# Softmax's sum moved to GpSimd, TensorE's first products fed from a constant, and one convolution tap moved between two steps

### Which function is being tuned?

```python
# a 7-tap causal convolution over the sequence, its taps a softmax per head; then two MLPs in a row
w = np.exp(weight - np.max(weight, axis=-1, keepdims=True))
w = w / (np.sum(w, axis=-1, keepdims=True) + 1e-09)          # (8 heads, 7 taps)
out = np.einsum('hk,bskhg->bshg', w, x_unf)                  # x: (2, 4096, 192), 6 zeros ahead of each sequence
x = out.reshape(8192, 192)
h = x @ w_in1;  x = (h * np.clip(h + 3.0, 0.0, 6.0) / 6.0) @ w_out1             # 192 -> 2048 -> 192
h = x @ w_in2;  x = np.where(h > 0, h, np.exp(np.minimum(h, 0.0)) - 1.0) @ w_out2
```

### What was edited?

Softmax's sum is formed on GpSimd by four additions and one of 1e-9, in place of a reduction and an addition on VectorE between its taps; the reciprocal stays on VectorE and comes behind the fifth of its seven taps, not the third. TensorE's first products take the program's constant zero (one column, repeated) as both operands, and VectorE's memset of conv_b and the wait on it go; the fourth of these products is as wide as the others. The fourth of tile 1's taps on TensorE moves from behind the third to between the second and the third term of group 0's first product.

```diff
-        sb("filler", [P, 320])
+        tap_sum = sb("tap_sum", [P, 2, 3])
+        sb("filler", [P, 312])
...
         @block.gpsimd
+            pool.wait_ge(tap_exp, 2)
+            pool.wait_ge(tap_chain, 1)
+            nc.gpsimd.tensor_tensor(tap_sum[:, :, 0:3], taps[:, :, 0:3], taps[:, :, 3:6], ALU.add).then_inc(sum_done, 1)
+            pool.wait_ge(sum_done, 1)
+            nc.gpsimd.tensor_tensor(tap_sum[:, :, 0:1], tap_sum[:, :, 0:1], tap_sum[:, :, 1:2], ALU.add).then_inc(sum_done, 1)
+            nc.gpsimd.tensor_tensor(tap_sum[:, :, 2:3], tap_sum[:, :, 2:3], taps[:, :, 6:7], ALU.add).then_inc(sum_done, 1)
+            pool.wait_ge(sum_done, 3)
+            nc.gpsimd.tensor_tensor(tap_sum[:, :, 0:1], tap_sum[:, :, 0:1], tap_sum[:, :, 2:3], ALU.add).then_inc(sum_done, 1)
+            pool.wait_ge(sum_done, 4)
+            nc.gpsimd.tensor_scalar(tap_stat[:, :, 1:2], tap_sum[:, :, 0:1], 1e-9, None, ALU.add).then_inc(sum_done, 1)
...
         @block.vector
-            nc.vector.memset(conv_b[:, 0:HALF], 0.0).then_inc(zero_set, 1)
...
             first_tap_a(0)
-            dve.wait_ge(tap_exp, 2)
-            nc.vector.tensor_reduce(tap_stat[:, :, 1:2], taps[:, :, :], AX.X, ALU.add).then_inc(tap_chain, 1)
-            first_tap_a(1)
+            for k in range(1, TAPS - 2):
+                first_tap_a(k)
+            dve.wait_ge(sum_done, 5)
+            nc.vector.reciprocal(tap_stat[:, :, 2:3], tap_stat[:, :, 1:2]).then_inc(tap_chain, 1)
+            for k in range(TAPS - 2, TAPS):
+                first_tap_a(k)
+
             dve.wait_ge(tap_chain, 2)
-            nc.vector.tensor_scalar(tap_stat[:, :, 1:2], tap_stat[:, :, 1:2], 1e-9, None, ALU.add).then_inc(tap_chain, 1)
-            first_tap_a(2)
-            dve.wait_ge(tap_chain, 3)
-            nc.vector.reciprocal(tap_stat[:, :, 2:3], tap_stat[:, :, 1:2]).then_inc(tap_chain, 1)
-            for k in range(3, TAPS):
-                first_tap_a(k)
-
-            dve.wait_ge(tap_chain, 4)
...
         @block.tensor
-            def conv_rest(window, banks, taken, ahead):
+            def conv_rest(window, banks, taken, ahead, first=0, whole=True):
...
-                for k in range(taken):
+                for k in range(first, taken):
                     pe.wait_ge(diag_ready, k + 1)
...
-                                              start=k == 0, stop=k == taken - 1)
-                mm.then_inc(conv_b_done, 1)
+                                              start=k == 0, stop=whole and k == taken - 1)
+                if whole:
+                    mm.then_inc(conv_b_done, 1)
 
             def first_start():
 
-                pe.wait_ge(zero_set, 1)
                 for c in range(2 * CPG):
-                    n = HALF if c < 3 else HALF // 2
-                    nc.tensor.matmul(bank(0, c % 2)[:, 0:n], conv_b[:, 0:P], conv_b[:, 0:n], start=True, stop=True)
+                    zeros = nc.const_aps.tensor(0.0, [P, HALF], F32)
+                    nc.tensor.matmul(bank(0, c % 2)[:, 0:HALF], nc.const_aps.tensor(0.0, [P, P], F32), zeros,
+                                     start=True, stop=True)
                 pe.wait_ge(x0b_loaded, 16)
                 conv_rest(xwin_b, (bank(1, 0), bank(1, 1)), TAPS, 0)
                 pe.wait_ge(x1b_loaded, 16)
-                conv_rest(xnext_b, (acc_a[0], acc_b[0]), PE_TAPS, HALF)
+                conv_rest(xnext_b, (acc_a[0], acc_b[0]), PE_TAPS - 1, HALF, whole=False)
                 pe.wait_ge(w_hi, 2)
                 pe.wait_ge(conv_hi, 1)
                 in_rests(0, 0, start=True)
                 split(pe, 0, 1)
                 in_rests(0, 1)
+                conv_rest(xnext_b, (acc_a[0], acc_b[0]), PE_TAPS, HALF, first=PE_TAPS - 1)
                 pe.wait_ge(in1_ready, 1)
                 in_rests(0, 2)
```

More of the change, by code:

```diff
@@ L126, in build @@
         x1b_loaded = sem("x1b_loaded")
-        zero_set = sem("zero_set")
         ident_set = sem("ident_set")
@@ L138, in build @@
         tap_exp = sem("tap_exp")
+        sum_done = sem("sum_done")
         three_set = sem("three_set")
@@ L371, in _ @@
             high_weights(0)
-            act.wait_ge(tap_chain, 4)
+            act.wait_ge(tap_chain, 2)
             act.wait_ge(conv_b_done, 1)
@@ L655, in _ @@
                                     ALU.mult).then_inc(tap_chain, 1)
-            dve.wait_ge(tap_chain, 5)
+            dve.wait_ge(tap_chain, 3)
             low_part(0, 1)
@@ L681, in _ @@
                                             ALU.mult).then_inc(tap_chain, 1)
-            dve.wait_ge(tap_chain, 6)
+            dve.wait_ge(tap_chain, 4)
             def pair(i, kind):
```

### What does the profiler show before the change?

The page is one execution under the profiler, slowest core; times in us unless marked ns, Lnnn a source line. Parts: engine busy times, 40 slices in busy tenths (PEclk is TensorE's granted clock), DMA queues, the critical chain, the costliest instruction groups (busy, mean ns, idle before and its releaser), DMA issues.

```text
span 1118.1 us, 24067 instructions
## 1 busy us (share of the span) xinstructions
PE 1112.9 (100%) x9732; PEld 918.2 (82%) x9732; DVE 899.7 (80%) x966; ACT 633.0 (57%) x688; POOL 40.4 (4%) x39
## 2 busy tenths in 40 slices
PE   9999999999999999999999999999999999999998
PEld 7888888888888888888888888888888888888886
DVE  8797887878888788787878878888787887876776
ACT  7765655556555554655555555465555655546544
POOL 4322000000000000000000000000000000000000
PEclk9999999999999999999999999999999999999999
DMA  4310010100101001010010100001000010000000
GB/s 164 109 64 3 1 34 0 33 0 0 33 0 33 0 0 33 0 33 0 0 33 0 33 0 3 31 0 33 0 26 7 0 33 0 9 5 11 6 2 29
DMA packets 10664, 22.35 MB, mean 20 GB/s; under 512 B 1424, under 2 KB 1552, under 8 KB 10640
## 3 DMA queue, kind: packets, MB, share of 16 engines
q1 hardware_dynamic: 10496, 21.99, 6.1%
q10 hardware_dynamic: 144, 0.01, 0.0%
HBM read 15.70 MB, written 6.29 MB: 20 GB/s over the span
## 4 chain that ended last, share of the span: by engine, by line
PE 100%; ACT 0%; DVE 0%; issue 0%
PE h_ps L754 31%; PE acc_a L768 31%; PE acc_b L776 21%; PE h_ps L761 16%; PE h_ps L930 0%; PE h_ps L789 0%; PE h_ps L940 0%; PE acc_a L930 0%; PE acc_a L849 0%; PE acc_a L823 0%; PE acc_b L831 0%; PE acc_b L825 0%; PE acc_b L843 0%; PE acc_a L830 0%; PE acc_a L824 0%; ACT out_a L478 0%
## 5 line engine op out<-in xcount | busy, mean ns | idle before, releaser
L359 ACT CAST g_hi<-hidden 128x1024 fp32r<-128x1024 f32 x254 | 267.5, 1053 | 351.1 <-DVE hidden L590 238.1
L611 DVE TENSOR_TENSOR g_lo<-hidden,g_hi 128x1024 fp32r<-128x1024 f32 x254 | 310.8, 1223 | 126.5 <-ACT g_hi L359 126.5
L754 PE MATMUL h_ps<-in_hi_a,win_hi_a 64*128 64x512 f32 x1012 | 390.6, 386 | 0.0
L768 PE MATMUL acc_a<-g_hi,wout_hi_a 64*128 64x512 f32 x1012 | 390.6, 386 | 0.0
L754 PE MATMUL h_ps<-in_lo_a,win_hi_a 64*128 64x512 f32 x1012 | 390.6, 386 | 0.0
L768 PE MATMUL acc_a<-g_hi,wout_lo_a 64*128 64x512 f32 x1012 | 390.6, 386 | 0.0
L754 PE MATMUL h_ps<-in_hi_a,win_lo_a 64*128 64x512 f32 x1012 | 390.6, 386 | 0.0
L776 PE MATMUL acc_b<-g_hi,wout_b 64*128 64x512 f32 x1012 | 350.3, 386 | 0.0
L768 PE MATMUL acc_a<-g_lo,wout_hi_a 64*128 64x512 f32 x1012 | 310.0, 386 | 0.0
L776 PE MATMUL acc_b<-g_lo,wout_b 64*128 64x512 f32 x1012 | 310.0, 386 | 0.0
L754 PEld LDWEIGHTS h_ps<-in_lo_a,win_hi_a 64*128 64x128 f32 x1012 | 186.2, 184 | 19.9
(11 more groups left out here) (119 smaller groups left out, 1217.6 us busy)
## 6 DMA issues: line engine op xcount, KB each, us to landing
xwin_a<-x_win SPq DMA_DIRECT2D x16, 259.0 KB, 2.7
raw_in<-w_in SPq DMA_DIRECT2D x8, 512.0 KB, 3.9
out_t<-out_a SPq DMA_DIRECT2D x16, 256.0 KB, 2.9
xwin_b<-x_win SPq DMA_DIRECT2D x14, 259.0 KB, 2.9
raw_out<-w_out SPq DMA_DIRECT2D x8, 384.0 KB, 3.6
out_t<-out_b SPq DMA_DIRECT2D x16, 128.0 KB, 2.2
xnext_b<-x_win SPq DMA_DIRECT2D x1, 259.0 KB, 4.8
xwin_b<-x_first SPq DMA_DIRECT2D x1, 131.0 KB, 2.6
```

Of the source, the lines that this page charges most:

```text
L359: nc.scalar.copy(g_hi[:, g % PARTS, :], hidden[:, g % 2, :]).then_inc(hi_ready, 1)
L611: nc.vector.tensor_tensor(g_lo[:, g % PARTS, :], hidden[:, g % 2, :], g_hi[:, g % PARTS, :].bitcast(F32), ALU.subtract).then_inc(lo_ready, 1)
L754: return nc.tensor.matmul(bank(g, c), w[HALVES[r], columns(g, c)], x[HALVES[r], :], start=start, stop=c == 0 and r == 1 and term == 2)
L768: return nc.tensor.matmul(acc_a[acc][:, :], w[HALVES[r], g * CPG + c, :], x[HALVES[r], g % PARTS, c * TOK:(c + 1) * TOK], start=g == 0 and ...
```

### What were the times without the change?

| | before |
|---|---|
| median of 3 runs | 1119.71 us (1119.39 to 1119.74) |
| the profiled execution's own time | 1119.91 us |
| span of the profiled execution | 1118.1 us |
| TensorE matmul busy | 1112.9 us (100%) |
| VectorE busy | 899.7 us (80%) |
| ScalarE busy | 633.0 us (57%) |
| GpSimd busy | 40.4 us (4%) |
| chain that ended last | PE 100%; ACT 0%; DVE 0% |

### What was expected?

TensorE was taken to bound the kernel from about 17 us on, so only its earlier start counted: 0.2 us off 1119.71, and a little scatter, gave 1119.5 us, range 1118.9 to 1120.1.

### Did it help?

New time over old: 1.0014, so close to no change.

| | before | after |
|---|---|---|
| median of 22 executions, in turn on the same chip | 1119.35 us | 1120.75 us |
| ratio, with its 95% interval | | 1.0014 [1.0007, 1.002] |
| range | 1118.62 to 1119.94 us | 1120.24 to 1121.48 us |
| the profiled execution's own time | 1119.91 us | 1120.47 us |
| span of the profiled execution | 1118.1 us | 1118.7 us |

The change makes the kernel slower by 0.07 to 0.2%. (One of the 22 executions after took 3660.69 us at a granted clock of 0.296; it is left out of the range and the ratio, and without it the median after is 1120.72 us.)

The account below looks back on a forecast made before the run.

Parts of the forecast that it names:

- GpSimd's five additions should be over before the fifth tap.: Softmax's sum in the opening: GpSimd, idle until 7.13 us, finishes its additions before VectorE's fifth tap; no time counted.
- The opening counts only by how much earlier TensorE's unbroken stream begins.: Whole kernel: TensorE bounds it from about 17 us, busy 1054.09 of 1058.00 us from 60 us on.
- About 0.2 us: First convolution: TensorE starts some 0.4 us earlier; slow steps cost twice as much, so about 0.2 us is saved.
- if the quick pace follows the first matmul at a fixed distance: First convolution on TensorE: condition under which its quicker steps come 0.4 us earlier, saving about 0.2 us.
- The tap chain is worth nothing: Opening, VectorE: two small operations leave its tap chain, which ended at 8.92 us and was not last; no gain.
- the moved fourth tap gains nothing by itself: TensorE: the moved tap is the same work, and TensorE had no wait where it is put; no gain.
- The other side: Opening: GpSimd additions of about 0.9 us each delay reciprocal and first full product half a microsecond, 1120.2 us; slower 0.02.

### Why was the prediction wrong, and what held?

The forecast was 1119.5 us, between 1118.9 and 1120.1 us: 0.2 us gained by an earlier start of TensorE, and nothing lost elsewhere. It came out at 1120.75 us, on the other side of the kernel before.

**The main cause.** The change made the kernel slower (1120.75 us for 1119.35, ratio 1.0014 [1.0007, 1.002]) because GpSimd has six more instruction records, five operations and a wait. GpSimd pauses at one place of its instruction stream: in the trace about 0.44 us lie between the end of its wait and its operation there, elsewhere 0.09 or less. In all eight traces that place lies behind the same number of its records, 68, and a transfer of 8192 bytes on an instruction queue follows 0.6 to 0.9 us after the delayed operation begins. Before, the pause stood ahead of a subtraction at 87.90 us, where VectorE was already first and lost nothing. With six records more it stands three subtractions earlier, at 74.42 us. That subtraction holds a VectorE operation up (1.66 us for 1.31), VectorE loses its 0.11 us of lead at the next meeting, and four of its min-adds (a minimum and an addition on the hidden layer, ahead of the operation that sets TensorE's next bank free) run into GpSimd's subtractions: 1.23 us at 77.98 us, 1.78 at 86.93, 1.23 at 96.44 and at 105.38, for 0.69. Behind the last three TensorE loses 1.70 us. (The medians are only 1.40 us apart; whether the earlier start gave back the rest, these runs can't resolve.) That it is the number of instructions is shown by two runs, one from either side: the kernel before with six idle memsets more on GpSimd has the same ratio of 1.0014 [1.0005, 1.0023]; the change with two idle memsets more has 0.9998 [0.9989, 1.0007].

The Trainium skill, "Runtime: NRT & Kernel Launch", section "Instruction fetch mechanics", says that crossing a 16 KiB block of instructions costs one step of the fetch queue and is mostly hidden. That the pause is such a crossing is not shown: it is inferred from the transfer that follows it, which moved 8192 bytes, half of such a block. If it is one, it was not hidden here, with 0.44 us for 0.09.

**"GpSimd's five additions should be over before the fifth tap."** They were, at 5.40 us, and the reciprocal ran at 7.33 us. The step that failed is the unspoken one behind it: that work on an idle engine costs nothing, if it is over in time. Its results were in time; its number of instructions was not free. The forecast had no term for this.

**"The opening counts only by how much earlier TensorE's unbroken stream begins."** This failed: it took the stream for unbroken from about 17 us on. In the kernel before it is, but by a lead of 0.11 us between two other engines near 79 us, which TensorE's busy time of 1054.09 of 1058.00 us from 60 us on does not show. The row to look at is the min-add's, in the kernel before and in the change (shortest, median, longest ns):

```profile
L588 DVE TENSOR_SCALAR hidden<-hidden x127: 685/694/696, 78.8 to 1103.8; 128x1024 f32<-128x1024 f32 x127
```

```profile
L600 DVE TENSOR_SCALAR hidden<-hidden x127: 685/694/1785, 78.0 to 1104.4; 128x1024 f32<-128x1024 f32 x127
```

The median is the same; the harm is in four of 127.

**"About 0.2 us" for the earlier start of TensorE.** Not refuted, and not resolved. TensorE started 0.43 us earlier, as forecast. Between the first trace of either kernel the opening gained 1.16 us, and 1.14 us of it were still there at 85 us, so a gain in the opening does pass on, as was said. But most of this gain was the draw of two executions: the convolution of the unchanged kernel took 4.57 us in one trace and 3.80 in another, that of the change 3.45 and 4.37. With TensorE's part of the change alone (the constant zero, the wider product and the moved tap, softmax's sum left on VectorE) the kernel took 1119.04 us against 1119.11 (ratio 0.9998 [0.9989, 1.0007]), so the gain is too small for these runs. The condition "if the quick pace follows the first matmul at a fixed distance" fell: with starts at 1.20, 1.20, 0.77 and 0.77 us the quick pace came at 7.11, 5.55, 4.81 and 6.65 us.

**"The tap chain is worth nothing" and "the moved fourth tap gains nothing by itself".** The first held in effect: VectorE's taps ended at 9.01 us, for 8.92 before. Its reason, that the tap chain is not last, held only with a convolution as slow as before: in the change's first trace, where the convolution ended 1.15 us earlier, ScalarE waited 0.34 us for the chain (at 9.04 us), though TensorE's first full product still came 1.15 us earlier (10.95 for 12.10 us). The second was not tried apart; TensorE's whole part of the change showed no gain that these runs can measure.

**The other side.** The forecast named one way to a slower kernel: slow additions on GpSimd that hold back the reciprocal and with it the first full product, by half a microsecond. It did not happen, and half a microsecond is less than a third of the 1.70 us of loss that came from the same engine by another way.

### What carries over to other kernels?

An engine that is idle most of the time is still not free to load: its operations meet those of another engine at certain moments, and any further instruction on it can move those moments. When an unrelated stretch slows down after a small edit, compare each operation's longest duration with its median, and look at which of two engines came first; then add or remove idle instructions on the suspected engine, which tells a matter of place from a matter of work. A gain read from one pair of traces should be checked on a second trace of each kernel, since here 0.8 to 0.9 us were the draw of an execution.

### What did the runs show of the hardware?

Where two operations with all operands in SBUF met here, VectorE and GpSimd held each other up, and the one that had started first won. A VectorE operation that began while a GpSimd subtraction ran ended 0.54 to 0.55 us after it, whether it had begun 0.18 us behind GpSimd (at 74.60 us after the change) or 0.11 us (at 86.93 us); alone these two take 0.74 and 0.69 us, so no more than 0.2 us of them was done before GpSimd's operation was over; a GpSimd subtraction that began 0.11 us behind VectorE took 1.18 us for its usual 0.75 (78.94 us before). The operation with one operand in PSUM was not touched: at 88.17 us before it took 1.22 us beside GpSimd, its usual time. The Trainium skill, "SBUF — State Buffer", section "Who interferes with whom", states that the order of issue decides and the loser blocks fully; the trace agrees, but for those 0.2 us.

In the opening TensorE's steps of 256 columns came 0.43 us apart at first and 0.215 later, a factor of two, like that between its two levels of 1.2 and 2.4 GHz. The trace's record of the granted clock begins just where the pace changes, at 1.00, the level of 2.4 GHz; no clock is on record before that. A stretch without a record reads 1.00 in the profile's PEclk too, so that column does not show the slow stretch here, and the distance of the steps does. The moment lay between 4.8 and 7.1 us and was different in two executions of the same kernel; half the difference of the moments (0.78 and 0.92 us) accounts for the difference between those executions (0.77 and 0.93 us). The 33 executions of the kernel before spread by 1.6 us (1118.47 to 1120.06 us).
